# One run of P times v per attention unit instead of two, in a fused attention and MoE kernel

### What does this kernel compute?

```python
q_assign = argmax(q_n @ c_n.T)      # per head, 16 clusters
k_assign = argmax(k_n @ c_n.T)
mask = q_assign[:, :, :, None] == k_assign[:, :, None, :]
scores = scale * np.matmul(q, k.transpose(0, 1, 3, 2))
scores = np.where(mask, scores, -1000000000.0)
scores = scores - np.max(scores, axis=-1, keepdims=True)
attn = np.exp(scores)
attn = attn / (np.sum(attn, axis=-1, keepdims=True) + 1e-09)
attn_out = np.matmul(attn, v)
x = attn_out.transpose(0, 2, 1, 3).reshape(B * S, H * D)
h = ((x @ w1) * (x @ w2) @ w3) @ moe_w_out
h2 = h @ w_in
out = (h2 * np.clip(h2 + 3.0, 0.0, 6.0) / 6.0) @ w_out
```

### Which lines change?

The run of three key tiles after `transposes(s)` is taken out, and the run after `score(s + 6)` goes over all six. The matmuls are the same and as many, in the same order among themselves; nothing is changed on the other engines.

```diff
--- before.py
+++ after.py
@@ -1825,9 +1825,6 @@
                 if u == 0:
                     logits(3)
                 transposes(s)
-                if u:
-                    for t in range(ST // 2):
-                        p_times_v(u - 1, t)
                 transposes(s + 1)
                 score(s + 4)
                 if head(u + 2):
@@ -1840,7 +1837,7 @@
                 if u < UNITS - 1:
                     score(s + 6)
                 if u:
-                    for t in range(ST // 2, ST):
+                    for t in range(ST):
                         p_times_v(u - 1, t)
                 if u < UNITS - 1:
                     score(s + 7)
```

### What does the profiler show before the change?

One profiled execution on the slowest core, in us unless ns is written; L12 is line 12 of the kernel. 1 busy time (PEld: TensorE's weight loads), 2 busy tenths in 40 slices (PEclk: granted clock), 3 DMA queues, 4 the chain that ended last, 5 costly groups with the idle time before them and its releaser, 6 DMA issues.

```text
span 707.0 us, 12650 instructions
## 1 busy us (share of the span) xinstructions
PE 696.5 (99%) x4451; PEld 617.5 (87%) x4451; DVE 528.4 (75%) x774; ACT 406.3 (57%) x786; POOL 392.5 (56%) x404
## 2 busy tenths in 40 slices
PE   8999999999999999999999999999999999999998
PEld 6787676776767676999999999999999999999998
DVE  6228787878878796677997777878988487875684
ACT  6316566656665575444545544577776587875551
POOL 5954553453354465897978995847672445531000
PEclk9999999999999999999999999999999999999999
DMA  8646765665566413545257535277653579899404
GB/s 287 190 114 190 199 131 130 164 165 139 138 157 153 97 30 95 185 161 131 49 134 210 181 88 149 73 176 178 161 111 103 157 206 227 183 258 228 133 16 134
DMA packets 65582, 106.30 MB, mean 150 GB/s; under 512 B 12016, under 2 KB 44272, under 8 KB 63984
## 3 DMA queue, kind: packets, MB, share of 16 engines
q1 hardware_dynamic: 51552, 79.75, 39.2%
q0 software_dynamic: 5760, 20.97, 15.9%
q10 hardware_dynamic: 8208, 4.77, 2.4%
HBM read 67.67 MB, written 21.54 MB: 126 GB/s over the span
## 4 chain that ended last, share of the span: by engine, by line
PE 79%; DVE 9%; issue 4%; ACT 3%; POOL 3%; DMA 1%; SPq 0%; ACTq 0%; POOLq 0%; DVEq 0%
PE ps L1661 17%; PE ps L1663 16%; PE ps L1662 16%; PE ps L1789 9%; PE ps L1775 9%; PE ps L1763 5%; PE ps L1765 4%; DVE pair L1519 2%; DVE g_lo L1525 2%; POOL b_lo L735 1%; DVE part L1500 1%; PE ps L1730 1%; DMA wo_raw<-in_wo 1%; DVE neg_max L1379 1%; ACT b_hi L1051 1%
## 5 line engine op out<-in xcount | busy, mean ns | idle before, releaser
L735 POOL TENSOR_TENSOR b_lo<-stage,b_hi 128x512 fp32r<-128x512 f32 x66 | 84.6, 1282 | 61.9 <-ACT b_hi L1051 61.9
L1379 DVE TENSOR_REDUCE neg_max<-ps 128x1 f32<-128x768 f32 x96 | 91.2, 951 | 23.8 <-PE ps L1765 23.6
L956 ACT ACTIVATE probs<-ps,neg_max 128x768 f32<-128x768 f32 x96 | 86.9, 905 | 32.8 <-DVE neg_max L1379 31.6
L1661 PE MATMUL ps<-b_hi,o_hi 128*128 128x256 f32 x336 | 95.1, 283 | 0.3 <-DVE o_lo L1537 0.3
L1663 PE MATMUL ps<-b_hi,o_lo 128*128 128x256 f32 x336 | 95.0, 283 | 0.0
L1662 PE MATMUL ps<-b_lo,o_hi 128*128 128x256 f32 x336 | 95.0, 283 | 0.0
L1775 PEld LDWEIGHTS ps<-ident,probs 128*128 128x128 f32 x576 | 65.2, 140 | 18.9 <-issue 8.3
L1775 PE MATMUL ps<-ident,probs 128*128 128x128 f32 x576 | 79.3, 276 | 0.0
L1450 DVE COPY probs_t<-ps 128x512 f32<-128x512 f32 x96 | 63.9, 682 | 16.5 <-PE ps L1775 16.2
L1537 DVE TENSOR_TENSOR o_lo<-pair,o_hi 128x768 fp32r<-128x768 f32 x56 | 55.0, 996 | 22.1 <-ACT o_hi L1175 21.8
L1500 DVE TENSOR_TENSOR part<-part,ps 128x384 f32<-128x384 f32 x96 | 52.4, 548 | 24.4 <-PE ps L1663 16.7
(11 more groups left out here) (143 smaller groups left out, 1910.1 us busy)
## 6 DMA issues: line engine op xcount, KB each, us to landing
qk_ops<-qk_split SPq DMA_DIRECT2D x32, 384.0 KB, 5.6
pair<-pair POOLq DMA_DIRECT2D x32, 384.0 KB, 6.8
stage<-in_w SPq DMA_DIRECT2D x46, 256.0 KB, 3.5
w_sum<-in_wq SPq DMA_DIRECT2D x32, 256.0 KB, 3.9
stage<-in_wq SPq DMA_DIRECT2D x28, 256.0 KB, 2.9
qk_raw<-in_qk SPq DMA_DIRECT2D x16, 384.0 KB, 4.9
qk_ops<-qk_split SPq DMA_DIRECT2D x32, 192.0 KB, 5.1
sum_in<-w_sum SPq DMA_DIRECT2D x16, 384.0 KB, 4.3
```

The costliest lines, as they stand in the source:

```text
L735: nc.gpsimd.tensor_tensor(b_lo[n % 2][:, cols], stage[n % 2][:, cols], b_hi[n % 2][:, cols].bitcast(F32), ALU.subtract).then_inc(s_lo[half ...
L956: nc.scalar.activation(probs[g % PROBS][:].rearrange("p (a b) -> p a b", a=2), scores[g % 2], ACT.Exp, bias=neg_max[:, g:g + 1], scale=1.0 ...
L1379: nc.vector.tensor_reduce(neg_max[:, g:g + 1], scores[g % 2], AX.XY, ALU.max, negate=True).then_inc(s_max, 1)
L1661: nc.tensor.matmul(psum, w_hi, m_hi, start=start, stop=False, skip_group_check=read_between)
```

### How long did it take before?

| | before |
|---|---|
| time, median of 3 | 708.9 us |
| profiled execution, its own time | 708.84 us |
| its span in the trace | 707.0 us |
| PE busy | 696.5 us (99%) |
| DVE busy | 528.4 us (75%) |
| ACT busy | 406.3 us (57%) |
| POOL busy | 392.5 us (56%) |
| 60 to 280 us: PE, DVE, ACT busy | 217.74, 176.39, 137.28 us of 220 |

### What did the forecast say?

The prediction took TensorE and VectorE, with no slack between them, to bound the attention stage. It summed 708.9 + 10 (twelve units) + 4.5 (late units) = 723 us and named 722.5 us, between 716 and 727.

### What happened to the run time?

Slower: a run takes 2.5% more time than it did.

The changed kernel takes 726.63 us (median of 4 runs, 726.33 to 726.99) against 709.16 us before: the ratio is 1.0248, 95% interval [1.0231, 1.0266], slower by 17.5 us. The prediction was 722.5 us, with a range of 716 to 727.

The account below looks back on a forecast made before the run.

Parts of the forecast that it names:

- the first run is free where it stands, and the second place isn't: Attention stage: the first run costs TensorE nothing; the change removes 2.1 us ahead of VectorE's release and adds 2.1 behind.
- VectorE's release of the logit columns is what TensorE waits for: Attention units: the `is_equal` freeing the logit columns' ring bank holds TensorE's next transposes, a wait of about 1.0 us.
- The loop forecast: Per attention unit: 8.4 us VectorE, 0.4 transposes, 0.85 scores, 4.2 P times v, 0.85 scores: 14.7 against 13.85 us.
- The count of twelve such units: Attention stage: twelve units have the regular loop form and lose 0.85 us each, 10 us in all.
- The late units: Units 13 to 15: 2.1 us lost in 14, nearly that in 15, perhaps 0.7 in 13: 4.5 us.
- The other side: Attention: early release keeps TensorE full, merged runs save some 0.05 us per unit: 708.5 us; chances 0.02 faster, 0.05 no change.

### Why was the prediction right, and where it was not?

**The outcome and its cause.** The kernel became 17.5 us slower (726.6 against 709.2 us; 722.5 was forecast, 716 to 727 the range). The main cause is that both runs of P times v, 4.1 us, now stand in series with a chain through ScalarE and GpSimd, where the first run used to stand beside that chain. (The one-hot columns, which GpSimd makes for a unit ahead, say which cluster a query or key belongs to. `x_hi` is ScalarE's rounded copy of a finished unit's output, and GpSimd's `x_low` computes what the rounding left.) The chain starts with TensorE's scores and transposes behind the long run (3.3 us), goes through two copies on ScalarE and its cast of `x_hi` (1.5 us), through GpSimd's `x_low` and the three instructions that make the one-hot columns (2.7 us), and comes back to TensorE, which waited for them 13.3 us in 13 units; in a unit of the kernel before they were ready 0.85 us early, and its view of waits has no such row. From there to the next long run it is 3.2 us more, and with the run itself the loop is 14.96 us, where a unit took 13.87. VectorE's `best_rank`, which the one-hots need as well, ended 0.1 to 0.5 us after `x_low` had started, so it was close behind but not last. That GpSimd's order holds TensorE is shown by a run: with the one-hots ahead of `x_low` the wait fell to 3.7 us and the kernel took 722.7 us. That `x_low` itself waited for ScalarE is read from the code and the trace, and no run moved it.

**The forecast that the first run is free where it stands, and the second place isn't: right.** TensorE loses nothing by the first run, as the others' chain is at work beside it. With two of the three tiles put back there the kernel took 710.7 us and 13.87 us per unit, with one 717.4 us and 14.33, with none 726.6 us and 14.96. The slack is larger than one tile of 0.68 us and smaller than two, which agrees with the 0.85 us in the trace of before. With all six tiles at the first place it took 715.6 us: that side had too little slack as well, for the exponential of slot s + 4, but more of it.

**The forecast that VectorE's release of the logit columns is what TensorE waits for: this step failed.** It was the second floor, not the first. I followed TensorE's waits on VectorE and left out the edge through GpSimd, since in the trace of before nobody waited for it. TensorE did wait 1.0 us per unit, as forecast, but for the one-hots; that the two numbers agree is chance. In the changed kernel the release ends at 176.96 and the long run starts 1.74 us later, against 1.34 us before the change: the release had 0.4 us to spare, because the one-hots had already cost 1.0 us. With the one-hots made ahead of `x_low`, their wait fell to 3.7 us, but a unit only to 14.6 us; with them used later on TensorE instead, again 14.6 us. When `best_rank` was also moved into VectorE's idle time, a unit took 14.1 us and the kernel 715.3 us. That move feeds the one-hots earlier and shortens VectorE's chain at once, so the runs show a second floor of 14.6 us that `best_rank` belongs to. Its naming as the release is the reading of the timelines, and their numbers fit: in both kernels the long run starts 1.34 us after the release, and VectorE's chain ahead of it, 8.2 us in the one and 7.7 in the other, makes the difference of 0.5 us between their units. The loop forecast, with 8.4 us of VectorE (the rows it was read from give 8.3, the changed kernel 8.2) and 14.7 us in all, 0.85 us lost per unit, was thus a good sum for the second floor (14.6 us); the first cost 1.05 to 1.1 us.

**The count of twelve such units: 10 us forecast, 10.2 us measured, partly by chance.** Units 1 and 2 lost nothing over the kernel before, and the ten behind them 1.05 us each instead of 0.85. With the long run in units 1 to 12 alone the kernel took 719.7 us, and its span was 717.5 us against 707.0 before, 10.5 us more.

**The late units: 4.5 us forecast, 7.3 us in the trace.** Units 14 and 15 lost 1.9 us each, near the forecast (2.1 and nearly that); TensorE waits there for exponentials, 4.1 us in all, which stand behind a VectorE that has no rest ahead of its copies, as the forecast had it. Unit 13 was put at 0.7 us and took 3.4. There GpSimd has `x_low` and one 1.0 us instruction of the factors ahead of the one-hots, so TensorE waited 1.93 us. With the long run in units 13 to 15 alone, unit 13 lost 1.8 us, and the three 5.6 us. The other 1.6 us are TensorE's clock. In the changed kernel the windows around that wait (stretch: us, PE, PEld, DVE, ACT, POOL busy (instructions), PEclk, DMA share, GB/s) are:

```profile
247.00:250.80 3.80, 1.87 (x13) 1.30 (x12) 3.77 (x7) 1.87 (x4) 3.63 (x6) 1.00 1.02 216
250.80:254.50 3.70, 3.67 (x18) 3.60 (x19) 1.83 (x3) 1.62 (x4) 3.46 (x4) 0.56 0.61 123
```

From the one-hots to the long run it took 4.64 us there (250.83 to 255.47), and 3.02 us in the kernel with the long run in the late units alone (241.39 to 244.41). The prediction had no term for the clock.

**The total.** The terms of the forecast (708.9 us, 10 for the twelve units, 4.5 for the late ones) add up to 723.4 us, and 722.5 was named. The measured 726.6 us lies 0.4 us inside the range. That the range held, with the wrong wait in the sum and no term for the clock, is partly luck.

**The other side: ruled out.** The forecast's strongest way to no change was that VectorE's release comes early enough. To make it and the one-hots early by reordering took the kernel with one long run to 715.3 us, not to 708.5, and the same order with two runs gained nothing (ratio 1.0001): that kernel, with TensorE busy 99% of the attention, is set by TensorE's own work.

### What carries over to other kernels?

A block of work on the busiest engine is free only where the others' chain has slack beside it. Before moving it, list every semaphore that the engine passes between the old place and the new one, with the slack of each; an engine at 54% that nobody waits for, with a 1.0 us instruction queued ahead of three of 0.5 us, became the first limit here. Move in steps: one tile cost the regular units nothing, two 0.46 us and three 1.1 us a unit, so the loss starts where the slack ends and isn't in proportion. The Trainium skill, Perfetto Trace Analysis, Optimization Strategy, has the same order of work: find the gap on the saturated engine, then the semaphore that it waits on, then make that dependency start sooner. This case's traces agree and add that the next wait stood only 0.4 us per unit below: taking the first away brought a unit from 14.96 to 14.6 us, not to 13.87.

### What did the hardware show that was not expected?

TensorE's granted clock fell from 1.00 to 0.50 (2.4 to 1.2 GHz; it reads 0.50 from 253.0 to 254.5) after a wait of 1.93 us in unit 13 of the changed kernel, and cost 1.6 us. With the same 1.93 us wait in the same unit, and two short runs in each unit before it, it stayed at 1.00 in the profiled execution. With the one-hots made first it stayed up in unit 13, and was low in unit 15, behind waits of 0.39 and 1.60 us on the exponential, in the stretch from 278 to 282 us:

```profile
278.00:282.00 4.00, 3.91 (x18) 3.41 (x20) 3.24 (x6) 2.56 (x6) 1.96 (x2) 0.61 0.14 49
```

The changed kernel had those two waits in its unit 15 (0.40 and 1.61 us) as well, and its twelve transposes behind them took 1.47 us there, at the full clock, against 2.74 us in this one. Executions of one and the same kernel differ in this too. Of the kernel in which TensorE uses the one-hots only behind the scores of slot s + 5, two had a mean granted clock of 1.000 and took 721.2 and 721.8 us, two had 0.998 and took 722.8 and 723.2; in the changed kernel all four had 0.997 or 0.998. So which of several such waits costs a stretch at the low clock depends on something that the waits themselves don't tell, and one trace in which the clock stayed up doesn't show that the order of work keeps it up. The Trainium skill, TensorE: Matmul & The Clock Gate, Part 1, states that the window in which the engine's activity is watched is free-running and doesn't start anew with a kernel; equal waits, and executions of one kernel, with and without a fall agree with that, though no run here separates it from other reasons.
